# A router whose weights are held in TensorE while the tokens stream, and order terms made of bf16 numbers

### What is the reference?

```python
N, D, E, F = (3072, 384, 8, 1024)
skip_score = x @ w_skip
do_compute = skip_score > 0
xc = x[do_compute]
logits = xc @ w_gate
e_idx = np.argmax(logits, axis=1)
probs = softmax(logits)
gate_w = probs[np.arange(len(xc)), e_idx]
for e in range(E):
    mask = e_idx == e
    h = np.maximum(xc[mask] @ w1[e], 0.0)
    y[mask] = gate_w[mask, None] * (h @ w2[e])
out[do_compute] = xc + y
```

### What was edited?

The router's weights (128 x 9) become the stationary side, and 512 transposed tokens stream past them, three matmuls for a group. The logits then lie as 9 partitions x 512 tokens; VectorE copies them out of the accumulator, and four small transposes for each group turn them back to lie by token. The transposes of one group come after the matmuls of the next. In the order terms the 0/1 marks, the places and the numbers that they are compared with or multiplied by become bf16; two small operands are made at the start of the stage; and the product of marks and row number moves from VectorE to ScalarE, ahead of the last of its 8 weight casts.

```diff
@@ -765,6 +765,7 @@
     R = mem["x"].rearrange("p (i n) -> p i n", i=NT)
     T = XT * TILE
     xT = mem["x_transposed"].rearrange("p (a k t) -> p a k t", a=2, k=KD)
+    LT = mem["logits_transposed"][:E1].rearrange("p (a t) -> p a t", a=2)
     w = mem["router"].rearrange("p (k e) -> p k e", k=KD)
     ident, below, ones = mem["identity"], mem["below"], mem["ones"]
     L = mem["logits"].rearrange("p (i e) -> p i e", i=NT)
...
@@ -781,17 +782,19 @@
     count, tiles_i, tiles_f, first = mem["count"], mem["tiles_int"].bitcast(I32), mem["tiles"], mem["first_tile"]
     bounds, bounds_i = mem["tile_ends"], mem["tile_bounds"].bitcast(I32)
     row, own_row, order = mem["count_up"], mem["own_row"], mem["order"]
-    place, place_i, tile_of, tile_of_i = mem["place"], mem["place_int"].bitcast(I32), mem["tile_of"], mem["tile_of_int"].bitcast(I32)
+    place_i, tile_of_i = mem["place_int"].bitcast(I32), mem["tile_of_int"].bitcast(I32)
+    place, tile_of = (mem[n].bitcast(BF16)[:, 0:NT] for n in ("place", "tile_of"))
     placed = mem["x_transposed"].bitcast(BF16)[:, 0:NT * TILE].rearrange("p (i t) -> p i t", i=NT)
-    here = mem["x_transposed"][:, NT * TILE // 2:NT * TILE // 2 + NT * NS].rearrange("p (i j) -> p i j", i=NT)
+    here = mem["x_transposed"].bitcast(BF16)[:, NT * TILE:NT * TILE + NT * NS].rearrange("p (i j) -> p i j", i=NT)
     tiled = mem["order_terms"].bitcast(BF16)[:, 0:NT * 2 * NS].rearrange("p (i c j) -> p i c j", i=NT, c=2)
-    back = mem["back"]
+
+    back_b, row_b = (mem[n].bitcast(BF16)[:, 0:w] for n, w in (("back", NT), ("count_up_half", P)))
     order_i = order.bitcast(I32).rearrange("p (c j) -> p c j", c=2)
     order_parts = mem["order_parts"].rearrange("p (c j) -> p c j", c=2)
     slot, slot_i = mem["slot"], mem["slot_int"].bitcast(I32)
-    psT = psum[0:2 * KD]
-    psL = psum[2 * KD][:, 0:NT * E1].rearrange("p (i e) -> p i e", i=NT)
+    psT, psLT = psum[0:2 * KD], psum[2 * KD][:E1, 0:T]
+    psL = psum[2 * KD + 1][:, 0:NT * E1].rearrange("p (i e) -> p i e", i=NT)
     psOrder = psum[2][:, 0:2 * NS].rearrange("p (c j) -> p c j", c=2)
     psR, psC = psum[0][:, 0:E * NT], psum[1][:, 0:E * NT]
...
@@ -857,7 +864,7 @@
         def _(pe):
             pe.wait_ge(s_const, 1)
             pe.wait_ge(s_w, 32)
-            for n in range(XG + 1):
+            for n in range(XG + 2):
                 if n < XG:
                     pe.wait_ge(s_x[n], 16)
                     for k in range(KD):
...
@@ -868,19 +875,26 @@
                             ins = nc.tensor.transpose(psT[n % 2 * KD + k][:, i * P:(i + 1) * P],
                                                       R[:, n * XT + i, k * P:(k + 1) * P], ident)
                         ins.then_inc(s_tr, 1)
-                if n:
-
-                    pe.wait_ge(s_ev, n * KD)
+                if 1 <= n <= XG:
+
+                    if n >= 2:
+                        pe.wait_ge(s_ltc, n - 1)
+                    for k in range(KD):
+                        pe.wait_ge(s_ev, (n - 1) * KD + k + 1)
+                        ins = nc.tensor.matmul(psLT, w[:, k], xT[:, (n - 1) % 2, k], start=(k == 0), stop=(k == KD - 1))
+                    ins.then_inc(s_lt, 1)
+                if n >= 2:
+                    pe.wait_ge(s_ltc, n - 1)
                     for i in range(XT):
-                        for k in range(KD):
-                            ins = nc.tensor.matmul(psL[:, (n - 1) * XT + i], xT[:, (n - 1) % 2, k, i * P:(i + 1) * P], w[:, k],
-                                                   start=(k == 0), stop=(k == KD - 1))
+                        ins = nc.tensor.transpose(psL[:, (n - 2) * XT + i], LT[:, n % 2, i * P:(i + 1) * P], ident[:E1, :E1])
                     ins.then_inc(s_lg, 1)
             pe.wait_ge(s_hot, 1)
             nc.tensor.matmul(psR, below, hot.rearrange("p e i -> p (e i)"), start=True, stop=True)
             nc.tensor.matmul(psC, ones, hot.rearrange("p e i -> p (e i)"), start=True, stop=True).then_inc(s_rank, 1)
             for i in range(NT):
+                if i == 0:
+                    pe.wait_ge(s_rows, 1)
                 if i % (NT // 3) == 0:
                     pe.wait_ge(s_placed, i // (NT // 3) + 1)
                 ins = nc.tensor.matmul(psOrder, placed[:, i], tiled[:, i], start=(i == 0), stop=(i == NT - 1))
...
@@ -892,7 +906,7 @@
                 for k in range(KD):
                     act.wait_ge(s_tr, n * KD + k + 1)
                     if n >= 2:
-                        act.wait_ge(s_lg, n - 1)
+                        act.wait_ge(s_lt, n - 1)
                     nc.scalar.copy(xT[:, n % 2, k], psT[n % 2 * KD + k]).then_inc(s_ev, 1)
             act.wait_ge(s_max, 1)
             nc.scalar.activation(cand, cand, ACT.Exp).then_inc(s_exp, 1)
...
@@ -900,6 +914,9 @@
             nc.scalar.copy(gates, gate.unsqueeze(2).broadcast_to([P, NT, GATES])).then_inc(s_gates, 1)
             for c in range(SPLITS):
+                if c == SPLITS - 1:
+                    act.wait_ge(s_here, 1)
+                    nc.scalar.activation(tiled[:, :, 0], here, ACT.Copy, scale=own_row[:, 0:1]).then_inc(s_rows, 1)
                 raw, high, low = split_part(mem["w_raw"][0], mem["w_split"][0], c)
                 if c % (SPLITS // 2) == 0:
                     act.wait_ge(s_raw[0][c // (SPLITS // 2)], 16)
...
@@ -913,6 +930,13 @@
                 return t.unsqueeze(2).broadcast_to([P, NT, E])
             dve.wait_ge(s_const, 1)
+            nc.vector.tensor_copy(row_b, row)
+            nc.vector.tensor_scalar(back_b, row[:, 0:NT], float(-NT), None, ALU.add)
+            for n in range(XG):
+                dve.wait_ge(s_lt, n + 1)
+                if n >= 2:
+                    dve.wait_ge(s_lg, n - 1)
+                nc.vector.tensor_copy(LT[:, n % 2], psLT).then_inc(s_ltc, 1)
             dve.wait_ge(s_lg, XG)
             nc.vector.tensor_copy(L, psL).then_inc(s_dve, 1)
             dve.wait_ge(s_dve, steps(1))
...
@@ -991,16 +1015,13 @@
             nc.vector.tensor_copy(tile_of, tile_of_i).then_inc(s_dve, 1)
             dve.wait_ge(s_dve, steps(1))
-            nc.vector.tensor_tensor(here, row[:, 0:NS].unsqueeze(1).broadcast_to([P, NT, NS]),
-                                    tile_of.unsqueeze(2).broadcast_to([P, NT, NS]), ALU.is_equal).then_inc(s_dve, 1)
-            dve.wait_ge(s_dve, steps(1))
-            nc.vector.tensor_scalar(tiled[:, :, 0], here, own_row[:, 0:1], None, ALU.mult)
-            nc.vector.tensor_scalar(back, row[:, 0:NT], float(-NT), None, ALU.add).then_inc(s_dve, 1)
-            dve.wait_ge(s_dve, steps(1))
-            nc.vector.tensor_tensor(tiled[:, :, 1], here, back.unsqueeze(2).broadcast_to([P, NT, NS]), ALU.mult)
+            nc.vector.tensor_tensor(here, row_b[:, 0:NS].unsqueeze(1).broadcast_to([P, NT, NS]),
+                                    tile_of.unsqueeze(2).broadcast_to([P, NT, NS]), ALU.is_equal).then_inc(s_here, 1)
+            dve.wait_ge(s_here, 1)
+            nc.vector.tensor_tensor(tiled[:, :, 1], here, back_b.unsqueeze(2).broadcast_to([P, NT, NS]), ALU.mult)
             for n in range(3):
                 part = slice(n * NT // 3, (n + 1) * NT // 3)
-                nc.vector.tensor_tensor(placed[:, part], row.unsqueeze(1).broadcast_to([P, NT // 3, TILE]),
+                nc.vector.tensor_tensor(placed[:, part], row_b.unsqueeze(1).broadcast_to([P, NT // 3, TILE]),
                                         place[:, part].unsqueeze(2).broadcast_to([P, NT // 3, TILE]),
                                         ALU.is_equal).then_inc(s_placed, 1)
             dve.wait_ge(s_order, 1)
...
@@ -1508,7 +1529,7 @@
             s_raw = [[sem(f"w{n}_{name}_loaded") for n in (1, 2)] for name in ("even", "odd")]
             with ExitStack() as scope:
                 mem |= memory(scope, x=NT * DM, below=P, ones=P, x_transposed=2 * KD * XT * TILE, router=KD * (E + 1),
-                              order_terms=2 * NT * NS, logits=NT * (E + 1), candidates=NT * E, hot=NT * E,
+                              order_terms=2 * NT * NS, logits_transposed=2 * XT * TILE, count_up_half=P // 2, logits=NT * (E + 1), candidates=NT * E, hot=NT * E,
                               before=NT * E, total=NT * E, within=NT * E, expert_index=NT * E, best=NT, arg=NT,
                               active=NT, count=E, tiles_int=E, tiles=E, first_tile=E, tile_ends=E + 1, same_expert=NT * E, count_up=P,
                               own_row=1, back=NT, gate=NT, gates=GATES * NT, slot=NT, slot_int=NT, order_parts=4 * NS, place=NT, place_int=NT, tile_of=NT, tile_of_int=NT)
```

More of the change, by code:

```diff
@@ L804, in routing @@
     s_ev = sem("x_transposed_copied")
+    s_lt = sem("logits_transposed_ready")
+    s_ltc = sem("logits_transposed_copied")
     s_lg = sem("logits_ready")
@@ L813, in routing @@
     s_gate = sem("gate_ready")
+    s_here = sem("tiles_marked")
+    s_rows = sem("rows_in_tiles_ready")
     s_gates = sem("gates_ready")
```

### What did one profiled run look like?

One profiled execution on the slowest core, in us unless ns is written; L12 is line 12 of the kernel. 1 busy time (PEld: TensorE's weight loads), 2 busy tenths in 40 slices (PEclk: granted clock), 3 DMA queues, 4 the chain that ended last, 5 costly groups with the idle time before them and its releaser, 6 DMA issues. The chain is left out here.

```text
span 1163.3 us, 16645 instructions
## 1 busy us (share of the span) xinstructions
PE 874.1 (75%) x5712; PEld 786.0 (68%) x5712; DVE 641.0 (55%) x1387; ACT 464.7 (40%) x811; POOL 72.0 (6%) x95
## 2 busy tenths in 40 slices
PE   0223389980232499969379999499999999999998
PEld 0213389970221399969379999478888888888887
DVE  5999945437999934520666677444333333333333
ACT  5665543215576432313235565233333233333322
POOL 1000000010000000000023342200000000000000
PEclk9766589995656699986579999789999999999999
DMA  3221121121121001229077662200100001000000
GB/s 103 80 81 62 33 90 43 42 64 41 45 78 61 21 22 43 62 56 347 7 258 242 228 228 101 79 28 1 55 1 30 25 1 55 1 28 1 28 1 28
DMA packets 43320, 81.36 MB, mean 70 GB/s; under 512 B 6978, under 2 KB 26714, under 8 KB 42976
## 3 DMA queue, kind: packets, MB, share of 16 engines
q1 hardware_dynamic: 36192, 64.71, 16.5%
q0 software_dynamic: 3712, 10.81, 3.3%
q10 hardware_dynamic: 3328, 4.72, 1.5%
HBM read 68.19 MB, written 12.91 MB: 70 GB/s over the span
## 5 line engine op out<-in xcount | busy, mean ns | idle before, releaser
L498 PE MATMUL banks<-attention 128*96 128x128 f32 x384 | 83.1, 410 | 226.5 <-ACT attention L261 138.1
L498 PEld LDWEIGHTS banks<-attention 128*96 128x96 f32 x384 | 73.0, 197 | 236.3 <-ACT attention L261 146.9
L1417 PE MATMUL banks<-dense_xT,w_even 128*128 128x512 f32 x864 | 215.1, 394 | 1.4 <-DVE dense_xT L1316 1.4
L1430 PE MATMUL banks<-dense_hT,w_out_split 128*128 128x512 f32 x864 | 211.6, 389 | 0.0
L1339 DVE TENSOR_TENSOR leaky<-low,banks 128x512 f32<-128x512 f32 x96 | 66.0, 687 | 256.7 <-ACT low L1379 256.7
L1417 PEld LDWEIGHTS banks<-dense_xT,w_even 128*128 128x128 f32 x864 | 162.4, 190 | 35.3 <-DVE dense_xT L1316 1.8
L1430 PEld LDWEIGHTS banks<-dense_hT,w_out_split 128*128 128x128 f32 x864 | 162.0, 188 | 34.6 <-DVE dense_hT L1342 0.8
L1379 ACT ACTIVATE low<-banks 128x512 f32<-128x512 f32 x96 | 57.4, 598 | 271.9 <-PE banks L1417 271.9
L549 PE MATMUL banks<-attention 96*96 96x96 f32 x512 | 85.9, 249 | 0.2
L551 PE MATMUL banks<-attention 96*96 96x96 f32 x512 | 85.2, 248 | 0.0
L400 DVE TENSOR_TENSOR attention<-attention 128x192 f32<-128x192 f32 x190 | 67.5, 356 | 5.8
(11 more groups left out here) (175 smaller groups left out, 1404.7 us busy)
## 6 DMA issues: line engine op xcount, KB each, us to landing
w_raw_even<-in_moe_w SPq DMA_DIRECT2D x8, 1536.0 KB, 6.9
w_raw_odd<-in_moe_w SPq DMA_DIRECT2D x8, 1536.0 KB, 9.3
attention<-in_a_re SPq DMA_DIRECT2D x16, 288.0 KB, 2.9
attention<-in_a_im SPq DMA_DIRECT2D x16, 288.0 KB, 3.3
attention<-in_v POOLq DMA_DIRECT2D x16, 288.0 KB, 4.9
attention<-in_k SPq DMA_DIRECT2D x16, 288.0 KB, 3.8
attention<-in_q SPq DMA_DIRECT2D x16, 288.0 KB, 4.2
x_rows<-attention ACTq DMA_DIRECT2D x16, 288.0 KB, 2.6
```

The lines of the kernel that those rows point to most:

```text
L498: ins = nc.tensor.transpose(psT[n % 4][:D2, i * P:(i + 1) * P], tile[:, (j % NB) * TPB + i].rearrange("p c d -> p (c d)"), ident)
L1417: ins = nc.tensor.matmul(psH[g % 3], W_in[:, a, k, f * P:(f + 1) * P], xT[:, n % 2, b, k], start=(k == 0 and (a, b) == SPLIT[0]), stop=(k ...
L1430: ins = nc.tensor.matmul(psO[m], W_out[:, a, f, m * P:(m + 1) * P], hT[:, g % HR, b], start=(f == 0 and (a, b) == SPLIT[0]), stop=(f == KF ...
```

### What were the times without the change?

| | us |
|---|---|
| median of 3 runs | 1166.69 (1166.52 to 1168.37) |
| profiled execution | 1164.93 |
| its span in the trace | 1163.3 |
| granted TensorE clock, mean of the span (1 is 2.4 GHz) | 0.868 |
| TensorE busy | 874.1 (75%) |
| VectorE busy | 641.0 (55%) |
| ScalarE busy | 464.7 (40%) |
| logit matmuls (L876), 144 passes of 72 instructions | 23.3 |
| transposes of x in routing (L868), 72 | 14.5 |
| VectorE idle before the logits (L917) | 46.9 |

### What happened to the run time?

The kernel now needs 0.87% less time.

| | before | after |
|---|---|---|
| median, us | 1168.37 (1166.52 to 1171.56, 5 runs) | 1159.4 (1155.89 to 1160.99, 5 runs) |
| profiled execution, us | 1164.93 | 1160.99 |
| its span, us | 1163.3 | 1159.4 |
| granted TensorE clock, mean of the span | 0.868 | 0.876 |

The ratio of the runs is 0.9913, 95% interval 0.9886 to 0.994: faster, by about 0.9%. The two profiled executions lie only 3.9 us apart, less than the medians, and both are needed to read the result.

A forecast was written before the change was run, and what follows sets the result against it. TensorE was taken to set the pace until the logits are there; 4.8 us less from a held high clock and 0.7 to 0.8 from ScalarE's product gave 1161 us, range 1157 to 1168.

The forecast's parts named there:

- That TensorE sets the pace until the logits are there, and that what is gained reaches the end almost whole: Routing up to the experts' first gather: VectorE waits 46.90 us for the last logit matmul; all in series, gains carry through.
- That the new form by itself is no gain (2.5 to 3.0 us a group against 2.74 at the same clock): Logit matmuls: six passes of 512 columns, at most about 0.50 us each, against 24 old passes in 2.74 at high clock.
- That the clock would hold: Logits' stretch: 512-column streams keep TensorE's clock high, as in the dense layer at 0.249 us a pass; 4.8 us less.
- The way to a slower end: Logits' stretch: clock drops low with nine columns holding weights; 45 us against 28.2, end near 1183; slower by over 0.2%: 0.14.
- 23.4 us for the new stretch: Third transposes to first logits work, high clock: 4 x 1.51 + 5 x 2.8 + 2.7 + 0.7 us.
- 28.2 us for the old stretch, and so 4.8 to gain, 5.7 in all (1166.69 to 1161): Old logits' stretch, 532.28 to 560.50 us: four transpose groups, five matmul groups without a gap; 23.4 expected, 4.8 less.
- 0.7 to 0.8 us from the product that ScalarE takes over: End of routing: ScalarE takes a product of 0.70 us while VectorE goes on; 0.7 to 0.8 us less.
- Nothing from bf16 operands: VectorE's order terms: bf16 gains nothing, since the second operand stays one number spread along the inner axis.

### Why the prediction held, and where its sizes were off

The main cause: the change keeps TensorE at its high clock while the logits are made. In the old form, TensorE alternated transposes with short matmuls that streamed nine columns; it was busy without a gap, and the granted clock still fell to 0.50 for most of that time, 0.64 on the mean. In the new form, which streams 512 columns past the router's weights, it stayed at 1.00. The stretch from the third group of transposes to the first work on the logits went from 28.22 to 22.36 us in the traces, and the kernel from 1168.37 to 1159.4 us (ratio 0.9913, 95% interval 0.9886 to 0.994). That the clock is the cause was shown by a kernel that kept the old form, its loads and its passes, and streamed 128 columns in place of nine, 119 of them zeros: its clock was 1.00, the stretch took 18.92 us and the kernel 1155.14 against 1167.73 in that series, ratio 0.9891 (0.9865 to 0.9917). Why the clock falls with nine columns stays open.

- *That TensorE sets the pace until the logits are there, and that what is gained reaches the end almost whole:* right in the main. In the traces the experts began 4.92 us earlier, and from there to the dense layer's first transposes it took 172.7 us before and 173.1 after, and from there to the end 410.2 and 410.9. So 3.9 of the 4.92 us reached the end of these two executions.
- *That the new form by itself is no gain (2.5 to 3.0 us a group against 2.74 at the same clock):* right, 2.74. With the transposes back to tokens, 0.41 a group, and two waits of 0.43 for the copy out of the accumulator, it is even a loss: 22.36 us against 18.92 of the old form with padded columns, both at a clock of 1.00.
- *That the clock would hold:* right, in three executions of three with the new router. It was inferred from the dense layer's time for a pass; in the trace of the kernel before, that layer does stand at 1.00 (808 to 1163 us). The way to a slower end, a clock at the low level in spite of the long streams, did not come about.
- *23.4 us for the new stretch:* 22.36. The sum added durations, and these overlap a little: from start to start a group of matmuls took 2.67 us in place of the assumed 2.8, a group of transposes 1.46 in place of 1.51, and the 24 transposes back about 4 x 0.34 + 2 x 0.41 = 2.2 in place of 2.74.
- *28.2 us for the old stretch, and so 4.8 to gain, 5.7 in all (1166.69 to 1161):* too small. The median fell by 9.0 us, by the interval 7.0 to 13.3. About 1 us of that is the new stretch, which was forecast too long; the rest points to the old stretch. Its 28.2 us were read from one execution, quicker (1164.93 us) than all five timed runs of the kernel before (1166.52 to 1171.56), and its length depends on when the clock falls and rises: in an execution with the old router and only the order terms changed it took 31.82 us at a clock of 0.56. Against 28.22 us the traces give a gain of 6.7 us for the change (with the 0.81 from the order terms), 5.9 for the new router alone and 9.3 for the old router with 128 columns streamed; against 31.82 they give 10.3, 9.5 and 12.9. The medians fell by 9.0 (10.7 in a second series), 9.5 and 12.6, which the longer stretch fits better each time. This is argued from two traces of the old form; how long its stretch takes in the mean was not measured.
- *0.7 to 0.8 us from the product that ScalarE takes over:* right in size, in part by luck. From the first work on the logits to the experts' first instruction, the end of routing, it took 19.87 us before and 19.06 after. The product gave only 0.61 of this; another 0.21 came from a small operand (`back`) that VectorE now makes at the start of the stage, which the prediction had not counted. With the new router and the old terms it was 19.88, with the old router and the new terms 19.06, so the 0.81 belongs to the terms. In times it cannot be told: the terms alone gave a ratio of 0.9984 (0.9958 to 1.0011).
- *Nothing from bf16 operands:* right; the comparison over 912 elements took 1.11 us before and after, the three over 1024 elements 3.49 in all both times. The Trainium skill, page "Vector Engine (DVE) Microarchitecture Reference", section "Performance modes — why throughput varies by op and dtype", reports that a two-source operation with 2-byte operands, one of them a single element read again and again, ran at the plain rate on trn2. Here, too, one operand is a single number spread along the inner axis, and the trace agrees.

The two profiled executions lie only 3.9 us apart, though the stretch and the end of routing gained 5.86 + 0.81 = 6.67. Of this, 0.21 went to a later first load, 1.02 was lost behind routing, and 1.54 went because the changed kernel's execution started late: the third group of transposes began 14.89 us after the issue of the first load, against 13.35 before (534.03 - 519.14, 532.28 - 518.93). Its first transposes waited for the load of the skip weights. The changed kernel run again began that group after 13.61 us, and kernels with the old router started early and late as well, so the change does not force it.

### What carries over to other kernels?

Before a stretch of short matmuls is rewritten, look at its granted clock beside its busy time: a TensorE that is busy for all of 12 us at a clock of 0.50 is not at its limit. A cheap test is to make each pass stream more columns, zeros if need be, and to see whether the same work gets shorter; here that alone brought the kernel to 0.9891 of its time, the rewrite to 0.9908 in the same series, and the two intervals overlap. And a length that hangs on the clock should be read from more than one execution before a gain is worked out from it.

### What did the runs show of the hardware that was not expected?

- TensorE was busy in 4.00 of 4.00 us in three steps on end, in transposes of 128 columns and matmuls that streamed nine, and was granted 0.50 in each. After the same transposes with matmuls that streamed 128 columns it was granted 1.00.
- The same old code of the logits' stretch took 28.22 us in the kernel before and 31.82 in the kernel with only the order terms changed, at granted clocks of 0.64 and 0.56; the new form took 22.36 in three executions of three.
- The load of 1.5 KB of skip weights landed between 4.0 and 6.7 us after its issue in six executions, and the first transposes waited for it each time.
